# Handing over the turned normalised tile in one piece or bank by bank

**Profiler page.** One profiled execution on the slowest core, in us unless ns is written; L12 is line 12 of the kernel. 1 busy time (PEld: TensorE's weight loads), 2 busy tenths in 40 slices (PEclk: granted clock), 3 DMA queues, 4 the chain that ended last, 5 costly groups with the idle time before them and its releaser, 6 DMA issues.

```text
span 657.1 us, 9800 instructions
## 1 busy us (share of the span) xinstructions
PE 581.0 (88%) x2886; PEld 435.5 (66%) x2887; DVE 403.6 (61%) x573; ACT 260.7 (40%) x419; POOL 269.3 (41%) x188
## 2 busy tenths in 40 slices
PE   3789999999999999999999996108999999999994
PEld 1556565565556566888888875006888888888883
DVE  3749888898889658656655662733245645645611
ACT  1254546454555532222222242223345555545510
POOL 4378888788797963222322235440000100000001
PEclk9989999999999999999999997557999999999998
DMA  6789596796663003000000003276244655665400
GB/s 189 168 229 234 134 254 169 179 236 153 181 165 90 12 1 129 0 1 0 0 0 0 0 1 128 84 268 225 97 154 177 230 208 178 223 227 179 152 20 31
DMA packets 39266, 83.90 MB, mean 128 GB/s; under 512 B 7485, under 2 KB 10429, under 8 KB 39232
## 3 DMA queue, kind: packets, MB, share of 16 engines
q1 hardware_dynamic: 31376, 71.04, 36.7%
q10 hardware_dynamic: 5616, 6.12, 3.6%
q0 software_dynamic: 2240, 6.31, 2.5%
HBM read 52.09 MB, written 12.35 MB: 98 GB/s over the span
## 4 chain that ended last, share of the span: by engine, by line
PE 71%; DMA 6%; ACT 6%; DVE 5%; issue 4%; ACTq 2%; POOL 2%; SPq 2%; DVEq 0%; POOLq 0%
PE PS L504 9%; PE PS L492 5%; PE PS L472 4%; PE PS L493 4%; PE PS L644 4%; PE PS L665 4%; PE PS L646 3%; PE PS L645 3%; PE PS L577 3%; PE PS L667 3%; PE PS L666 3%; PE PS L579 3%; PE PS L578 3%; PE PS L537 3%; PE PS L535 3%
## 5 line engine op out<-in xcount | busy, mean ns | idle before, releaser
L1042 ACT ACTIVATE at_PT<-PS 128x384 f32<-128x384 f32 x192 | 85.1, 491 | 104.2 <-PE PS L493 103.4
L964 DVE TENSOR_TENSOR at_W<-at_raw,at_W 128x2048 f32 (+1 forms) x30 | 68.0, 2290 | 72.4 <-ACT at_W L1110 69.8
L1256 POOL TENSOR_TENSOR at_acc<-at_acc,at_PT 128x768 f32<-128x768 f32 x64 | 107.9, 1686 | 10.4 <-ACT at_PT L1042 4.8
L731 DVE TENSOR_REDUCE sb_nm<-PS 128x1 f32<-128x768 f32 x96 | 90.1, 955 | 22.5 <-PE PS L472 18.2
L1331 POOL DMA_INDIRECT out<-at_yb,sb_to x16 | 15.8, 985 | 200.0 <-DVE at_yb L976 200.0
L1110 ACT ACTIVATE at_W<-at_raw 128x2048 f32 (+1 forms) x32 | 60.4, 1910 | 62.9 <-issue 33.7
L492 PE MATMUL PS<-at_A,at_B 102*128 102x384 f32 x192 | 75.5, 393 | 7.9 <-ACT at_PT L1042 7.9
L504 PE MATMUL PS<-at_PT,at_V 128*64 128x385 f32 x384 | 68.5, 490 | 2.2 <-ACT at_PT L1042 2.2
L1286 POOL TENSOR_TENSOR at_cn<-at_eb,sb_mv 128x1024 f32<-128x1024 f32 x12 | 22.7, 1893 | 108.8 <-DVE sb_mv L789 108.8
L493 PE MATMUL PS<-at_A,at_B 128*128 128x384 f32 x192 | 66.9, 349 | 0.0
L472 PE MATMUL PS<-at_B,at_A 76*128 76x384 f32 x192 | 57.3, 387 | 6.9 <-DMA at_B<-at_HB 4.9
(11 more groups left out here) (154 smaller groups left out, 1098.7 us busy)
## 6 DMA issues: line engine op xcount, KB each, us to landing
at_raw<-w SPq DMA_DIRECT2D x32, 1024.0 KB, 5.5
at_A<-at_H SPq DMA_DIRECT2D x32, 192.0 KB, 2.7
at_B<-at_H SPq DMA_DIRECT2D x28, 192.0 KB, 3.7
rows_by_expert<-at_empty SPq DMA_DIRECT2D x19, 257.0 KB, 5.7
at_XS<-rows_by_expert ACTq DMA_DIRECT2D x17, 256.0 KB, 2.7
at_stg<-w_solu SPq DMA_DIRECT2D x16, 256.0 KB, 4.4
at_V<-vP SPq DMA_DIRECT2D x16, 192.0 KB, 4.4
at_Re<-qT SPq DMA_DIRECT2D x4, 384.0 KB, 5.1
```

What stands on the lines that cost most here:

```text
L731: dve.tensor_reduce(nm[:, col:col + 1], slot(h, j), AX.XY, ALU.max, negate=True).then_inc(s_nm, 1)
L1042: fn(PT[:, kt, g, 0:HALF], PS[:, STB + g, 0:HALF], ACT.Exp, scale=SCALE).then_inc(s_exp, 1)
L1256: pool.tensor_tensor(total, PT[:, 0, :, 0:HALF] if kt == 1 else total, PT[:, kt, :, 0:HALF], ALU.add).then_inc(s_acc, 1)
```

**Old kernel.**

- median of 3 runs: 658.6 us (657.96 to 660.07)
- profiled execution: 659.02 us, span 657.1 us
- PE (TensorE) busy: 581.0 us, 88%
- DVE (VectorE) busy: 403.6 us, 61%
- ACT (ScalarE) busy: 260.7 us, 40%
- PE's share of the chain that ended last: 71%
- granted TensorE clock, 394 to 397 us: 1.00
- granted TensorE clock, 397 to 400 us: 0.51
- starts of the first and the eighth matmul of the last `project`: 397.30 us, 400.45 us

**Reference program.**

```python
x = attention(q, k, v, proj)          # masked by hash buckets, then laid out as (1536, 512)
# second part: the middle stage of the kernel
h = x @ w_in                          # (1536, 512) @ (512, 1024)
e = np.exp(h - h.max(-1)); sm = e / (e.sum(-1) + 1e-9)
solu = h * sm
ln = (solu - mean(solu)) / np.sqrt(var(solu) + 1e-6) * g_ln
x2 = ln @ w_out                       # (1536, 1024) @ (1024, 512)
# third part: one of 8 experts for each token
e_idx = argmax(x2 @ w_gate)
out = gate * sigmoid_gate * (relu(x2 @ w1[e_idx]) @ w2[e_idx])
```

**Change tried.** The copy to `lnh` and the subtraction that makes `lnl` are each split in two, one instruction per PSUM bank (128x512 instead of 128x1024). ScalarE waits for four transposes instead of eight before its first copy. TensorE waits for the first half of `lnl` before the first four pieces of `project` and for the second half before the last four, and `turn_ln` waits per bank for the subtraction that emptied it.

```diff
             def turn_ln(n, b, first):
                 pe.wait_ge(m_cn, n + 1)
-                wait(pe, m_evD, 0 if first and b == 0 else n)
                 for f in range(FB):
+                    if f % 4 == 0:
+                        wait(pe, m_evD, 0 if first and b == 0 else 2 * n - 1 + f // 4)
                     m = pe.transpose(PS[:, 4 + f // 4, (f % 4) * P:(f % 4 + 1) * P],
                                      cn[b][:, f * P:(f + 1) * P], ident)
                     if f % 4 == 3:
                         m.then_inc(m_t, 1)
 
             def project(n, b, first):
-                pe.wait_ge(m_evD, n + 1)
                 for f in range(FB):
+                    if f % 4 == 0:
+                        pe.wait_ge(m_evD, 2 * n + f // 4 + 1)
...
-                    dve.wait_ge(m_evA, n + 1)
-                    dve.tensor_tensor(two_banks(lnl[b]), PS[:, 4:6, :], two_banks(words(lnh[b])),
-                                      ALU.subtract).then_inc(m_evD, 1)
+                    for g in range(2):
+                        half = slice(g * 512, (g + 1) * 512)
+                        dve.wait_ge(m_evA, 2 * n + g + 1)
+                        dve.tensor_tensor(lnl[b][:, half], PS[:, 4 + g, :], words(lnh[b])[:, half],
+                                          ALU.subtract).then_inc(m_evD, 1)
...
-                    act.wait_ge(m_t, 2 * n + 2)
-                    fn(two_banks(lnh[b]), PS[:, 4:6, :], ACT.Copy).then_inc(m_evA, 1)
+                    for g in range(2):
+                        act.wait_ge(m_t, 2 * n + g + 1)
+                        fn(lnh[b][:, g * 512:(g + 1) * 512], PS[:, 4 + g, :], ACT.Copy).then_inc(m_evA, 1)
```

**Forecast.** TensorE was taken to set the middle stage's pace. Savings of 0.5 + 1.5 + 1.4 = 3.4 us (2.0 if the clock drop only moves), with a part lost to later waits, gave 655.6 us, between 654.2 and 657.3.

**After the run.** New time over old: 0.9953, so close to no change.

| | before | after |
|---|---|---|
| median of 13 runs each | 658.77 us (657.13 to 660.31) | 655.97 us (653.98 to 657.54) |
| ratio, with its 95% interval | | 0.9953 (0.9941 to 0.9965) |
| profiled execution | 659.02 us, span 657.1 us | 656.84 us, span 654.9 us |
| PE / DVE / ACT busy | 581.0 / 403.6 / 260.7 us | 579.8 / 404.3 / 260.8 us |

The ratio stands for 3.1 us less, with an interval of 2.3 to 3.9 us. Busy time hardly moved: VectorE works 0.7 us more, ScalarE 0.1 us, TensorE 1.2 us less. What changed is waiting, and one stretch of TensorE's clock.

The account below looks back on a forecast made before the run.

Parts of the forecast that it names:

- Steady tiles give nothing and cost nothing: Middle stage's steady tiles: the remainder is there before the projection is due, so halving the evictions gives nothing.
- the strongest case for slower: Eleven steady tiles: longer VectorE and ScalarE work delays each centred tile 0.15 us, giving 660.3 us; slower had chance 0.04.
- Tile 0 saves 0.5 us: First tile of the middle stage: TensorE waits for 0.68 us of subtraction instead of 1.23, saving 0.5 us.
- The wait at tile 11 saves 1.5 us: Last tile of the middle stage: TensorE can start its projection at about 395.8 instead of 397.30, saving 1.5 us.
- The clock saves 1.4 us: Start of the last projection: with the idle stretch closed, TensorE's clock stays at 2.4 GHz, for 1.4 us more.
- waits further on: Behind the savings at both ends: later waits were expected to take an unsized part of the 3.4 us sum.
- the clock holds: At the last projection: no half clock, making the sum 3.4 us, against 2.0 if the drop only moves.

**Why the prediction was right.**

Predicted were 655.6 us in a range of 654.2 to 657.3, some 3 us less than before; measured were 655.97 us against 658.77. The main cause of the gain is the last tile of the middle stage. Nothing is left there to hide the copy and the subtraction behind, and bank by bank TensorE starts the last projection 2.20 us behind the tile's first transpose, where it was 3.60. With tile 11 alone split the kernel took 655.45 us against 658.09, 2.3 us less.

Point by point:

- **Steady tiles give nothing and cost nothing.** Right. With tiles 1 to 10 alone split the ratio was 1.0001 (0.9988 to 1.0015), and the last tile began at 144.63 us after the first, as before (144.66). The remainder was there 1.1 us before TensorE got to it, and with halves 1.9 us. So the strongest case for slower, a delay of 0.15 us in each of eleven tiles, didn't come. The delay itself was put too high: two halves kept ScalarE 1.09 us instead of 1.02 and VectorE 1.29 instead of 1.23, 0.06 to 0.07 us more, since the second begins before the first one's record ends. The second half of the copy ended earlier than the whole copy had, since the first started four transposes sooner.
- **Tile 0 saves 0.5 us.** Right: its projection starts 0.52 us sooner, and with tile 0 alone split the whole 0.54 us are still there at tile 11. In the time alone this was not to be seen (ratio 0.9992, 0.9979 to 1.0006).
- **The wait at tile 11 saves 1.5 us.** Right within 0.1 us: 1.40. Where TensorE waited for both halves but ScalarE and VectorE still worked by banks, 0.80 us of it remained. So 0.80 come from the overlap of those two engines, and 0.60 from TensorE's use of the first half.
- **The clock saves 1.4 us.** The mechanism was right; the size came from one profile, and the prediction leaned to all of it. In the profile before, TensorE's clock fell from 2.4 to 1.2 GHz (granted 0.51 from 397 to 400 us) after the 1.7 us of waiting, and the first eight matmuls of the projection took 3.15 us from first start to last. In the profile after it stayed at 1.00 and they took 1.72. With the wait kept but filled with six unused products, two sets of runs took 0.9 and 1.5 us less than before, and a third, with a second hole filled as well, 1.3. So the idle time costs clock, and the clock time. But the fall isn't there in each run: of two profiles with tile 11 handed over whole and the same 1.75 us of waiting, one lost the clock and one didn't. Less the 1.40 us of shorter waiting at tile 11 and 0.52 at tile 0, the two measurements of the full change leave 1.2 and 0.3 us for the clock, and that of tile 11 alone split leaves 0.9. With the two fillings of that hole alone this makes five estimates, 1.0 us on the mean, each good to some 0.8 us. So the term was probably somewhat too large, and the lean toward "the clock holds" was right in its sign.

The sum by these terms is 0.52 + 1.40 + 1.0 = 2.9 us, where the prediction's terms gave 3.4 and its forecast some 3.0. The two measurements of the full change give 3.1 us (2.3 to 3.9) and 2.2 us (1.5 to 3.0), on both sides of it. That the first median fell within 0.4 us of the forecast is partly luck: the second measurement lies 0.8 us under the forecast gain. The prediction took a part off its sum for waits further on. No such loss shows up to the routing: counted from tile 0's transposes, the scatter of the routing starts 3.77 us sooner in the profiled pair, which holds the full clock term and 0.39 us of logits that ran faster. In the full change's second profile it starts at the same distance within 0.02 us.

The Trainium skill (TensorE: Matmul & The Clock Gate, section What's actually happening) says that the observation behind the clock gate runs free and doesn't start with the kernel. By that rule the same hole would be punished in some runs and not in others, which fits the two profiles with equal waits. The same page's advice against idle gaps (section Why this matters for your kernels) names longer ones than the 1.7 us here. This case disagrees: the clock fell behind a wait of 1.70 us and, in another profile, behind one of 1.75 us. In the profile before, TensorE had been busy for 3.2 of the 6 us from 391 to 397 us.

What stays open is how often the clock falls in the kernel before, and how much each of the two holes around tile 11 adds to it. With the one hole filled and with both, a run spent 50.4 us of its span at half clock by the mean clock of the runs, against 53.7 before, so these runs don't tell the two holes apart.

**What to carry to other kernels.**

Handing a tile over bank by bank is worth what the consumer waits, and in a pipeline that keeps the bounding engine busy this is nothing except in the first and the last tile; look for the gain there, and carry the split on through the short serial chain behind the last tile, where each step that overlaps the next gave more (0.63 us here). A hole of TensorE can cost nearly its own length again through the clock, but not in each run. Don't read that term off one profile. Fill the hole with unused work over many runs and measure what it gives back; a mean clock of the whole run tells how much half clock there was, and not where. Where a stage ahead of the change shifts by 1 or 2 us from run to run, measure distances inside the profile and not absolute times.

**What was unexpected of the hardware.**

- Adding six unused 128x512 products to a 1.7 us wait made the kernel faster: ratios 0.9986 (0.9973 to 0.9998) and 0.9977 (0.9963 to 0.9992).
- The steady tiles are reproduced to 0.04 us over 140 us of trace, from tile 0's projection to tile 11's transposes (139.70 to 139.74 us in eleven of the twelve profiles; the twelfth has tile 11's transposes in another order), while the start of that stretch moves by 2 us between profiles.
- Splitting a PSUM copy costs little: at tile 11 two of 128x512 kept ScalarE 1.09 us against 1.02 for one of 128x1024, and the two subtractions kept VectorE 1.29 us against 1.23. The durations of the single halves (0.60 and 0.69 us) add up to more, because the records of two that follow each other overlap.
- Two profiles with the same wait of 1.75 us ahead of the last projection ran it at full clock in one case and lost 1.6 us of it in the other.
